# Where six raw loads, a weight sum, the first product of the second phase and a weight block stand: attention and two feed-forward layers on one core

## The chip, the core and the metric

The kernel runs on one core of one Trainium2 chip. The core has a matrix engine (TensorE, PE in the profile; PEld is its weight load), VectorE (DVE), ScalarE (ACT), GpSimd (POOL) and SyncE (SP), which here issues every transfer between HBM and the on-chip memory. The metric is the time of one execution on the device in microseconds; lower is better.

## What is computed

```python
# attention in chunks of 64 keys, per head
scores = scale * q_c @ k_c.T
attn = exp(scores - max) ; attn = attn / (sum(attn) + 1e-9)
x = attn @ v_c                                   # 4608 tokens x 512
# first layer
h = x @ w_in                                     # 512 -> 2048
g = np.maximum(h, 0.0) + np.log1p(np.exp(-np.abs(h)))
y = g @ w_out                                    # 2048 -> 512
# second layer
h = np.maximum(np.maximum(y @ w1, y @ w2), y @ w3)   # 512 -> 768, three times
out = h @ w_out2                                 # 768 -> 512
```

## The kernel before, in words

The 4608 tokens are nine tiles of 512 (`t`), kept feature-major. Each float32 operand is split into a rounded part (`_hi`) and the rest (`_lo`), and a product is three matmuls: hi x hi, lo x hi, hi x lo. Every engine has its own instruction list, in the order in which the code writes it; semaphores hold the lists together, and an instruction that waits holds up all that stands behind it on its engine.

**First phase.** `tile(t)` on each engine runs over 16 blocks `f` of 128 hidden features. TensorE computes `hidden(t, f)` (12 matmuls of 512 columns) and, two blocks later, `output(t, f)` (another 12, into four PSUM banks `y_ps`); between them ScalarE and VectorE compute g of that block and split it (`round_g` on ScalarE, `split_g` on VectorE, L653 and L874). The attention of the next tile is worked in between. The four slices of y of a tile are copied into `stage` (`copy_y`, two on ScalarE, two on VectorE) and stored to HBM (`store_y` on SP); the fourth slice takes the place of the first, so its copy waits for the first one's store.

Beside this, the first phase prepares the second: Strassen's scheme needs for each of nine weight blocks ("quads", 0 to 8) seven matrices, 63 in all, that are weight quarters or sums of them. `combo_at(t, f)` says which of the 63 is made at which place; ScalarE rounds it (`round_combo`, L670), VectorE splits it one block later (`split_combo`), SP stores it to `w_scratch` (`store_combo`, 256 KB). ScalarE's next rounding waits for that store to land. Fourteen of the 63 fall into the last tile, at f = 0 to 13.

**Second phase.** For each tile, `quad(t, q_)` runs over the nine blocks with seven Strassen products each, M1, M2, M5, M6, M3, M7 and, one block later, M4 (`fourth`); a product (`strassen`, L558 to L561) is six matmuls of 256 columns. Blocks 0, 1, 3, 5 and 7 are resident: they are loaded once (`load_resident`), block 0 into `res_qkv`, the others into `res_win`. Blocks 2, 4, 6 and 8 are streamed into the one buffer `slot`, seven transfers of 256 KB each, one for each product, issued when the same product of the streamed block before is done (`load_slot`). The tile's own seven operands (`t_hi`, `t_lo`) come from y by sums (`first_sums`, and two more in `split_tile`), casts on ScalarE (`round_t`) and splits on VectorE (`split_t`). ScalarE copies products out of PSUM (`s1` after M1, `s5` after M5, `u2` after M6, `u3` after M7); VectorE makes the four quarters of the block from them and takes the running maximum (L1023 to L1040; `max_c21` at L1006). TensorE's M1 of a block waits for the maximum of the block two before it, since they share a PSUM bank. At the end of a tile the output stage multiplies by `w_out2`.

`w_out2` is six more blocks of raw weights: SP loads them into three buffers `raw` (`load_weights`, L288), POOL rounds and splits them (L422, L424). The last three loads wait until POOL has freed a buffer.

**The order on SP around the change.** In the last tile: `store_y` at f = 1; at each f the store of the sum of f - 1; at f = 2 the seven loads of block 0 and four of y of tile 0; at f = 8 block 1; behind the tile block 3, block 5, then (when all outputs are done) the seven slot loads of block 2, `store_y` of the last tile, block 7, the six raw loads, the y loads of tile 1, and the slot loads of blocks 4, 6 and 8 (`for c, q_ in enumerate(STREAMED)`). VectorE, behind the tile: first sums, the last `split_g`, `split_tile(0)`, `copy_y` for slices 1 and 3, then the quads. ScalarE: the last `round_g`, seven `round_t` with the copies of slices 0 and 2 in between, then the quads.

On-chip addresses follow from the order of the allocations; `skew_*` and `fill_*` are unused pads between them.

Of the kernel before, what the change touches and what calls it, by code (L numbers as in the profile page):

```python
# [23 lines left out]
P = 128  # L24
# [12 lines left out]
def build(nc, q, k, v, w_in, w_out, w_max, w_out2, out):  # L37
# [23 lines left out]
    with ExitStack() as ctx:  # L61
# [62 lines left out]
        sb("skew_b", [P, 48], into=ph2)  # L124
# [6 lines left out]
        sb("fill_b", [P, 464], into=ph2)  # L131
# [138 lines left out]
        def _(sp):  # L270
# [157 lines left out]
        def _(pe):  # L428
# [73 lines left out]

            def tile(t, first, last, ahead):
# [19 lines left out]
                if last:  # L523
                    output(t, FB - 1, first)
# [19 lines left out]
            def strassen(t, q_, i, ps, opens):  # L544


                if q_ == 0:
                    pe.wait_ge(t_split, 7 * t + i + 1)
                if q_ in STREAMED:
                    pe.wait_ge(slot_loaded[i], 16 * (len(STREAMED) * t + STREAMED.index(q_) + 1))  # L550
                    w = slot[:, i]
                else:
                    if t == 0:
                        pe.wait_ge(res_loaded[q_], 16 * 7)
                    w = resident[q_][:, i]
                for kt in range(2):
                    hi, lo = w[:, 0, P * kt:P * kt + P], w[:, 1, P * kt:P * kt + P]
                    pe.matmul(ps, hi, t_hi[:, i, kt], start=opens and kt == 0, stop=False,  # L558
                              skip_group_check=True)
                    pe.matmul(ps, lo, t_hi[:, i, kt], start=False, stop=False, skip_group_check=True)  # L560
                    mm = pe.matmul(ps, hi, t_lo[:, i, kt], start=False, stop=kt == 1,  # L561
                                   skip_group_check=True)
                mm.then_inc(prod_done[i], 1)

# [4 lines left out]
            def quad(t, q_):  # L569
# [7 lines left out]
                strassen(t, q_, M1, x_ps[b], True)  # L577
# [50 lines left out]
        def _(act):  # L628
# [42 lines left out]

            def tile(t, slot, first, last, ahead):
                for f in range(FB):
# [58 lines left out]
            def round_t(t, i):  # L732
                if t > 0:
                    act.wait_ge(prod_done[i], QUADS * t)
                elif i == 0:
                    act.wait_ge(y_step, KT * (FB * NT - 2))
                if i < 2:
                    for kt in (2 * i, 2 * i + 1):
                        act.wait_ge(y_loaded[kt], 16 * (t + 1))
                if i in (M5, M6, M7, M4):  # L740
                    act.wait_ge({M5: t1_done, M6: t2_done, M7: t3_done, M4: t4_done}[i], t + 1)
                nc.scalar.copy(t_hi[:, i], t_from[i]).then_inc(t_hi_done, 1)

# [13 lines left out]
            def quad(t, q_):  # L757
                n, b = QUADS * t + q_, q_ % 2
                p, j = q_ // J, q_ % J
# [4 lines left out]
                nc.scalar.copy(s1[:, b], x_ps[b]).then_inc(s1_copied, 1)  # L764
                act.wait_ge(prod_done[M5], n + 1)
# [338 lines left out]
```

## Time and profile before

| | |
|---|---|
| three runs | 1442.64, 1444.29, 1447.31 us; median 1444.29 |
| the profiled execution | 1442.55 us, its span 1440.8 us |
| granted clock of TensorE, mean | 0.993 |
| TensorE busy | 1393.0 us |
| VectorE, ScalarE busy | 969.3 us, 727.2 us |
| moved by DMA | 164.72 MB, 114 GB/s over the span |
| first phase ends, second begins | near 872 us |

Times in the views are microseconds from the start of the span. A row of the timeline is one instruction (or a run of the same ones): start, duration, engine, source line, operation, what it writes and reads, and in square brackets how long the engine had been idle and what ended that. Matmuls overlap, so their durations (0.39 us for 512 columns, 0.28 for 256) are longer than their distance. In the view by stretches, a figure such as 20.00 (x90) is an engine's busy time and the number of its instructions that touch the stretch, PEclk is the granted clock (1.00 is 2.4 GHz), and DMA is the busy share of the 16 DMA engines.

### The profile page before, as it was taken

The page shows a single profiled execution, that of the slowest core. Times are in us where ns is not written, and L with a number is a line of the kernel's source. Part 1 is how long each engine was busy: PE and PEld are TensorE (multiplying, and loading weights), DVE is VectorE, ACT ScalarE, POOL GpSimd, SP SyncE. Part 2 cuts the span into 40 slices and gives each one's busy share as a digit, 9 for nine tenths or more (in the row PEclk, how much of TensorE's full clock was granted, in tenths as well). Part 3 has the DMA queues.
Part 4 walks back from the last instruction along what each step waited for, and adds up shares of the span by engine and source line. Part 5 has one row for each costly group of instructions (what it writes and reads, how often), then busy time and mean ns, then how long its engine had stood idle before and what let it go on. Part 6 is the DMA issues. An engine that isn't in the chain of part 4 may idle for free.

```text
span 1440.8 us, 25555 instructions
## 1 busy us (share of the span) xinstructions
PE 1393.0 (97%) x9826; PEld 1214.3 (84%) x9826; DVE 969.3 (67%) x1759; ACT 727.2 (50%) x1394; POOL 82.5 (6%) x82
## 2 busy tenths in 40 slices
PE   5899999999999999999999997899999999999999
PEld 4678888888888888888888786899999999999998
DVE  6887888888888878788886566445445463454633
ACT  4555665656566565666565663233333343333432
POOL 6660000000000000000000002100000000000000
PEclk9999999999999999999999999899999999999999
DMA  7322122112121121212201446735545454454532
GB/s 240 114 93 74 48 86 79 55 59 89 55 93 67 59 96 44 104 59 67 82 29 67 140 143 231 233 125 161 168 140 182 130 172 147 159 165 146 162 125 88
DMA packets 89689, 164.72 MB, mean 114 GB/s; under 512 B 9952, under 2 KB 9952, under 8 KB 89568
## 3 DMA queue, kind: packets, MB, share of 16 engines
q1 hardware_dynamic: 89568, 163.09, 34.4%
q8 instruction: 78, 1.28, 0.4%
q14 instruction: 43, 0.35, 0.1%
HBM read 127.66 MB, written 35.39 MB: 113 GB/s over the span
## 4 chain that ended last, share of the span: by engine, by line
PE 78%; DVE 12%; ACT 3%; DMA 3%; issue 2%; SPq 1%; POOL 0%; DVEq 0%; POOLq 0%; ACTq 0%
PE pair L431 17%; PE pair L432 16%; PE pair L433 16%; PE pair L560 9%; PE pair L558 9%; PE pair L561 9%; DVE gsum L941 2%; DVE expo L936 2%; DVE probs_t L862 2%; DVE gsum L944 2%; ACT g_hi L653 1%; PE pair L473 1%; DVE g_lo L874 1%; PE pair L445 1%; DMA w_scratch<-combo 1%
## 5 line engine op out<-in xcount | busy, mean ns | idle before, releaser
L431 PE MATMUL pair<-x_hi,win_hi 128*128 128x512 f32 x576 | 229.1, 398 | 3.7 <-DVE gsum L944 3.7
L431 PE MATMUL pair<-g_hi,wout_hi 128*128 128x512 f32 x576 | 224.4, 390 | 2.3 <-DVE g_lo L874 2.3
L432 PE MATMUL pair<-x_hi,win_lo 128*128 128x512 f32 x576 | 225.2, 391 | 0.0
L433 PE MATMUL pair<-x_lo,win_hi 128*128 128x512 f32 x576 | 225.2, 391 | 0.0
L432 PE MATMUL pair<-g_hi,wout_lo 128*128 128x512 f32 x576 | 224.1, 389 | 0.0
L433 PE MATMUL pair<-g_lo,wout_hi 128*128 128x512 f32 x576 | 224.0, 389 | 0.0
L653 ACT CAST g_hi<-gsum 128x512 fp32r<-128x512 f32 x144 | 89.4, 621 | 239.8 <-DVE gsum L944 231.4
L874 DVE TENSOR_TENSOR g_lo<-gsum,g_hi 128x512 fp32r<-128x512 f32 x144 | 103.4, 718 | 81.3 <-ACT g_hi L653 81.3
L558 PE MATMUL pair<-t_hi,slot 128*128 128x256 f32 x504 | 141.6, 281 | 13.7 <-DMA slot<-w_scratch 13.7
L936 DVE SCALAR_TENSOR_TENSOR expo<-gsum,expo 128x512 f32<-128x512 f32 x144 | 102.0, 708 | 61.3 <-ACT gsum L692 60.1
L560 PE MATMUL pair<-t_hi,slot 128*128 128x256 f32 x504 | 141.9, 282 | 0.0
L561 PE MATMUL pair<-t_lo,slot 128*128 128x256 f32 x504 | 141.5, 281 | 0.0
L560 PE MATMUL pair<-t_hi,res_win 128*128 128x256 f32 x504 | 141.0, 280 | 0.0
L561 PE MATMUL pair<-t_lo,res_win 128*128 128x256 f32 x504 | 140.6, 279 | 0.0
L558 PE MATMUL pair<-t_hi,res_win 128*128 128x256 f32 x504 | 140.5, 279 | 0.0
L431 PEld LDWEIGHTS pair<-x_hi,win_hi 128*128 128x128 f32 x576 | 108.6, 189 | 28.6 <-DVE gsum L944 4.7
L431 PEld LDWEIGHTS pair<-g_hi,wout_hi 128*128 128x128 f32 x576 | 108.1, 188 | 26.0 <-DVE g_lo L874 3.5
L433 PEld LDWEIGHTS pair<-x_lo,win_hi 128*128 128x128 f32 x576 | 108.6, 189 | 23.0
L433 PEld LDWEIGHTS pair<-g_lo,wout_hi 128*128 128x128 f32 x576 | 108.1, 188 | 22.4
L432 PEld LDWEIGHTS pair<-g_hi,wout_lo 128*128 128x128 f32 x576 | 108.2, 188 | 22.3
L432 PEld LDWEIGHTS pair<-x_hi,win_lo 128*128 128x128 f32 x576 | 108.7, 189 | 21.6
L685 ACT ACTIVATE expo<-pair 128x512 f32<-128x512 f32 x144 | 85.8, 596 | 56.6 <-PE pair L433 56.5
(106 smaller groups left out, 2685.8 us busy)
## 6 DMA issues: line engine op xcount, KB each, us to landing
slot<-w_scratch SPq DMA_DIRECT2D x252, 256.0 KB, 3.3
w_scratch<-combo SPq DMA_DIRECT2D x63, 256.0 KB, 2.0
q_sb<-q_dram SPq DMA_DIRECT2D x36, 256.0 KB, 2.9
k_sb<-k_dram SPq DMA_DIRECT2D x36, 256.0 KB, 3.2
v_sb<-v_dram SPq DMA_DIRECT2D x36, 256.0 KB, 3.4
y_scratch<-stage SPq DMA_DIRECT2D x36, 256.0 KB, 2.3
y_raw<-y_scratch SPq DMA_DIRECT2D x36, 256.0 KB, 3.8
out_dram<-stage SPq DMA_DIRECT2D x36, 256.0 KB, 2.0
```

Source lines behind the costliest of these rows:

```text
L431: pe.matmul(ps, w_hi, x_hi_, start=start, stop=False)
L432: pe.matmul(ps, w_lo, x_hi_, start=False, stop=False)
L433: return pe.matmul(ps, w_hi, x_lo_, start=False, stop=stop)
L558: pe.matmul(ps, hi, t_hi[:, i, kt], start=opens and kt == 0, stop=False, skip_group_check=True)
L560: pe.matmul(ps, lo, t_hi[:, i, kt], start=False, stop=False, skip_group_check=True)
L561: mm = pe.matmul(ps, hi, t_lo[:, i, kt], start=False, stop=kt == 1, skip_group_check=True)
L653: nc.scalar.copy(g_hi[:, f % 2], gsum[:, f % 2]).then_inc(g_hi_done, 1)
L685: nc.scalar.activation(expo[:, f % 2], h_ps[f % 2], ACT.Abs).then_inc(abs_done, 1)
L862: step = nc.vector.transpose(probs_t[to, :, :, q_], src[:, :, :, l])
L874: nc.vector.tensor_tensor(g_lo[:, f % 2], gsum[:, f % 2], g_hi[:, f % 2].bitcast(F32), ALU.subtract).then_inc(g_split, 1)
L936: nc.vector.scalar_tensor_tensor(out=expo[:, b], in0=gsum[:, b], scalar=1.0, in1=expo[:, b], op0=ALU.subtract, op1=ALU.subtract).then_inc( ...
L941: nc.vector.tensor_tensor(gsum[:, b], logs[:], expo[:, b], ALU.subtract)\
```

## The change

What it does, part by part.

- `combo_at`: the last tile makes no weight sum at f = 1; the others move one f later, the last to f = 14.
- SP issues three raw loads instead of six ahead of the tile loop, and the other three behind the slot loads of block 6 (`c == 1`) of the first tile.
- TensorE computes M1 of block 0 of the first tile ahead of the last output of the first phase. For that, `first_sums(0)` stands at f = 8 of the last tile on VectorE and `split_t(0, 0)` at its end, and the first three `round_t` at f = 12, 13 and 14 on ScalarE, waiting for outputs 0 to 6.
- ScalarE, behind the tile: one `round_t`, the copy of y slice 0, the copy of M1 (`copy_first`), three more `round_t`, and the copy of slice 2 behind block 0. VectorE: the copy of slice 1 where it was, the copy of slice 3 behind block 0.
- `split_tile`: the sum for M6 stands ahead of the second and third split.
- Pad `skew_b` 48 to 16 elements, `fill_b` 464 to 496: `res_qkv`, `y_raw`, `t_sum`, `s1`, `u2` and `u3` lie 128 bytes lower, the rest where it was.

```diff
-        sb("skew_b", [P, 48], into=ph2)
+        sb("skew_b", [P, 16], into=ph2)
...
-        sb("fill_b", [P, 464], into=ph2)
+        sb("fill_b", [P, 496], into=ph2)
...
-            if t == NT - 1 and 0 <= f < 14:
-                return 7 * (NT - 2) + f
+            if t == NT - 1 and f in (0, *range(2, 15)):
+                return 7 * (NT - 2) + max(f - 1, 0)
...
             load_resident(7)
-            for i in range(N1, len(blocks)):
+            for i in range(N1, N1 + RAW):
                 load_weights(i)
...
+                    if t == 0 and c == 1:
+                        for i in range(N1 + RAW, len(blocks)):
+                            load_weights(i)
...
                 if last:
+                    pe.wait_ge(g_done, FB * NT - 1)
+                    strassen(0, 0, M1, x_ps[0], True)
                     output(t, FB - 1, first)
...
-                strassen(t, q_, M1, x_ps[b], True)
+                if n > 0:
+                    strassen(t, q_, M1, x_ps[b], True)
...
+            def round_t(t, i):
+                if t > 0:
+                    act.wait_ge(prod_done[i], QUADS * t)
+                elif i == 0:
+                    act.wait_ge(y_step, KT * (FB * (NT - 1) + 7))
...
+                    if last and f in (12, 13, 14):
+                        round_t(0, f - 12)
...
-            for i in range(7):
+            round_t(0, 3)
+            copy_last_y(0)
+            copy_first(0, 0)
+            for i in range(4, 7):
                 round_t(0, i)
-                if i in (1, 3):
-                    d = i - 1
-                    act.wait_ge(y_step, KT * (FB * NT - 1) + d + 1)
-                    nc.scalar.copy(stage[:, Y_SLOT[d]], y_ps[d]).then_inc(y_copied[0], 1)
             for t in range(NT):
                 for q_ in range(QUADS):
                     quad(t, q_)
+                    if t == 0 and q_ == 0:
+                        copy_last_y(2)
...
+            def split_tile(t):
+                if t > 0:
+                    split_t(t, 0)
+                dve.wait_ge(t_split, 7 * t + 1)
+                nc.vector.tensor_tensor(B11, B22, t_sum[:], ALU.subtract).then_inc(t2_done, 1)
+                split_t(t, 1)
+                split_t(t, 2)
...
+                    if last and f == 8:
+                        first_sums(0)
+                    if last and f == FB - 1:
+                        split_t(0, 0)
...
-            first_sums(0)
             split_g(NT - 1, FB - 1)
             split_tile(0)
-            copy_y(NT - 1)
+            copy_y(NT - 1, 1)
             for t in range(NT):
                 for q_ in range(QUADS):
                     quad(t, q_)
+                    if t == 0 and q_ == 0:
+                        copy_y(NT - 1, 3)
```

How the instructions then stand, at three places. SP's list from `store_y` at f = 1 of the last tile on, before (L295 stores y, L303 a weight sum, L314 loads a resident block, L308 y, L299 raw weights for the sums):

```order
L295 DMA y_scratch<-stage 128x512 x4
L303 DMA w_scratch<-combo 128x512 x2
L314 DMA res_qkv<-w_scratch 128x512 x7
L308 DMA y_raw<-y_scratch 128x512 x4
L303 DMA w_scratch<-combo 128x512 x4
L299 DMA pair_raw<-w_max_dram 128x512 x2
```

And now:

```order
L295 DMA y_scratch<-stage 128x512 x4
L303 DMA w_scratch<-combo 128x512
L314 DMA res_qkv<-w_scratch 128x512 x7
L308 DMA y_raw<-y_scratch 128x512 x4
L303 DMA w_scratch<-combo 128x512 x5
L299 DMA pair_raw<-w_max_dram 128x512 x2
```

One store has moved from ahead of the eleven loads to behind them.

SP's list from the loads of block 1 to the slot loads of the first tile, before (L318 loads a product of a streamed block, L288 raw weights):

```order
L314 DMA res_win<-w_scratch 128x512 x7
L303 DMA w_scratch<-combo 128x512 x6
L314 DMA res_win<-w_scratch 128x512 x14
L318 DMA slot<-w_scratch 128x512 x7
L295 DMA y_scratch<-stage 128x512 x4
L314 DMA res_win<-w_scratch 128x512 x7
L288 DMA raw<-w_out_dram 128x512 x6
L308 DMA y_raw<-y_scratch 128x512 x4
L318 DMA slot<-w_scratch 128x512 x28
```

And now:

```order
L314 DMA res_win<-w_scratch 128x512 x7
L303 DMA w_scratch<-combo 128x512 x7
L314 DMA res_win<-w_scratch 128x512 x14
L318 DMA slot<-w_scratch 128x512 x7
L295 DMA y_scratch<-stage 128x512 x4
L314 DMA res_win<-w_scratch 128x512 x7
L288 DMA raw<-w_out_dram 128x512 x3
L308 DMA y_raw<-y_scratch 128x512 x4
L318 DMA slot<-w_scratch 128x512 x14
L288 DMA raw<-w_out_dram 128x512 x3
L318 DMA slot<-w_scratch 128x512 x14
```

A seventh store stands ahead of blocks 3 and 5, and three raw loads have moved into the middle of the slot loads.

VectorE's list from the last splits of tile 0 to the first maximum of the lower left quarter, before (L882 copies a y slice, L1023, L1028 and L1037 make quarters of a block, L1032 and L1040 take maxima, L1006 is `max_c21`):

```order
L980 TENSOR_TENSOR t_lo<-t_sum,t_hi 128x512
L882 COPY stage<-pair 128x512 x2
L1023 TENSOR_TENSOR best<-pair,s 128x256
L1028 TENSOR_TENSOR best<-pair,u 128x256
L1037 TENSOR_TENSOR best<-u,s 128x256
L1023 TENSOR_TENSOR left<-pair,s 128x256
L1028 TENSOR_TENSOR left<-pair,u 128x256
L1032 TENSOR_TENSOR best<-best,left 128x512
L1037 TENSOR_TENSOR right<-u,s 128x256
L1040 TENSOR_TENSOR best<-best,right 128x256
L1023 TENSOR_TENSOR left<-pair,s 128x256
L1006 TENSOR_TENSOR best<-pair,best 128x256
```

And now (the same operations have other line numbers):

```order
L900 COPY stage<-pair 128x512
L1051 TENSOR_TENSOR best<-pair,s 128x256
L1056 TENSOR_TENSOR best<-pair,u 128x256
L1065 TENSOR_TENSOR best<-u,s 128x256
L900 COPY stage<-pair 128x512
L1051 TENSOR_TENSOR left<-pair,s 128x256
L1056 TENSOR_TENSOR left<-pair,u 128x256
L1060 TENSOR_TENSOR best<-best,left 128x512
L1065 TENSOR_TENSOR right<-u,s 128x256
L1068 TENSOR_TENSOR best<-best,right 128x256
L1051 TENSOR_TENSOR left<-pair,s 128x256
L1034 TENSOR_TENSOR best<-pair,best 128x256
```

The second copy of a y slice, the one that waits for a store, has moved behind the three steps of block 0; it still stands ahead of block 1 and of the first maximum.

## Rows read from the trace of the kernel before

**Rows 1.** Page, part 1: busy us, share of the span, instructions

```profile
PE 1393.0 (97%) x9826; PEld 1214.3 (84%) x9826; DVE 969.3 (67%) x1759; ACT 727.2 (50%) x1394; POOL 82.5 (6%) x82
```

**Rows 2.** Timeline of TensorE around the start of block 4

```profile
892.38 0.28 PE L561 MATMUL pair<-t_lo,res_win 128*128 128x256 f32 x1
906.31 0.55 PE L558 MATMUL pair<-t_hi,slot 128*128 128x256 f32 x1 [13.66 <-DMA slot<-w_scratch]
...
910.92 0.28 PE L558 MATMUL pair<-t_hi,slot 128*128 128x256 f32 x1
```

**Rows 3.** Timeline of SP's issues, end of the first phase and start of the second

```profile
794.77 3.23 SPq L314 DMA_DIRECT2D res_qkv<-w_scratch  x7
...
858.70 7.79 SPq L314 DMA_DIRECT2D res_win<-w_scratch  x14
872.49 3.17 SPq L318 DMA_DIRECT2D slot<-w_scratch  x7
875.70 7.69 SPq L295 DMA_DIRECT2D y_scratch<-stage  x4
883.49 3.25 SPq L314 DMA_DIRECT2D res_win<-w_scratch  x7
886.78 12.67 SPq L288 DMA_DIRECT2D raw<-w_out_dram  x6
```

**Rows 4.** Instructions of line L314, 780 to 915: issue to landing

```profile
DMA to landing us min/median/max: 2.7/4.3/5.8
```

**Rows 5.** Chain that ended last, in order of time: start, us, what

```profile
800.00 6.22 DMA w_scratch<-combo
...
875.70 6.56 DMA y_scratch<-stage
```

**Rows 6.** Timeline of TensorE early in the last tile of the first phase

```profile
808.01 0.50 PE L431 MATMUL pair<-g_hi,wout_hi 128*128 128x512 f32 x1 [1.60 <-DVE g_lo L874]
...
811.29 0.50 PE L431 MATMUL pair<-x_hi,win_hi 128*128 128x512 f32 x1 [0.23 <-DVE gsum L944]
...
811.63 0.40 PE L432 MATMUL pair<-x_hi,win_lo 128*128 128x512 f32 x1
...
811.87 0.39 PE L433 MATMUL pair<-x_lo,win_hi 128*128 128x512 f32 x1
```

**Rows 7.** Timeline of TensorE around the end of the first phase

```profile
869.40 0.50 PE L431 MATMUL pair<-g_hi,wout_hi 128*128 128x512 f32 x1 [0.69 <-DVE g_lo L874]
...
875.98 0.39 PE L558 MATMUL pair<-t_hi,res_qkv 128*128 128x256 f32 x1 [1.45 <-ACT s L764]
```

**Rows 8.** Timeline of VectorE, blocks 0 to 3 of the first tile

```profile
882.36 0.69 DVE L882 COPY stage<-pair 128x512 f32<-128x512 f32 x1 [5.21 <-DMA y_scratch<-stage]
...
883.96 0.42 DVE L1023 TENSOR_TENSOR left<-pair,s 128x256 f32<-128x256 f32 x1
...
886.57 0.42 DVE L1006 TENSOR_TENSOR best<-pair,best 128x256 f32<-128x256 f32 x1
...
893.09 1.51 DVE L1037 TENSOR_TENSOR best<-u,s 128x256 f32<-128x256 f32 x1 [0.66 <-ACT u L777]
```

**Rows 9.** View by stretches: us, PE, PEld, DVE, ACT, POOL, PEclk, DMA, GB/s

```profile
820.00:840.00 20.00, 20.00 (x90) 16.54 (x89) 11.55 (x20) 13.07 (x24) 0.00 (x0) 1.00 0.45 152
...
862.00:870.00 8.00, 7.31 (x33) 5.74 (x32) 5.32 (x9) 4.78 (x8) 0.00 (x0) 1.00 1.01 351
874.00:882.00 8.00, 6.55 (x57) 6.35 (x56) 2.83 (x5) 4.25 (x12) 0.00 (x0) 1.00 0.93 320
...
903.00:909.00 6.00, 2.69 (x12) 2.72 (x13) 0.00 (x0) 0.37 (x1) 1.70 (x2) 0.50 1.03 377
```

**Rows 10.** View by stretches, TensorE alone: us, PE busy, PEclk, DMA, GB/s

```profile
878.21:892.15 13.94, 13.94 (x125) 1.00 0.82 293
...
954.20:993.80 39.60, 39.60 (x339) 1.00 0.56 176
```

**Rows 11.** Timeline of TensorE inside block 0 of the second tile

```profile
953.07 0.31 PE L558 MATMUL pair<-t_hi,res_qkv 128*128 128x256 f32 x1
```

More of the change, by code:

```diff
@@ L501, in output, with strassen @@
                             g_hi[:, f % 2], g_lo[:, f % 2], f == 0, f == FB - 1).then_inc(y_step, 1)
+            def strassen(t, q_, i, ps, opens):
+                if q_ == 0:
+                    pe.wait_ge(t_split, 7 * t + i + 1)
+                if q_ in STREAMED:
+                    pe.wait_ge(slot_loaded[i], 16 * (len(STREAMED) * t + STREAMED.index(q_) + 1))
+                    w = slot[:, i]
+                else:
+                    if t == 0:
+                        pe.wait_ge(res_loaded[q_], 16 * 7)
+                    w = resident[q_][:, i]
+                for kt in range(2):
+                    hi, lo = w[:, 0, P * kt:P * kt + P], w[:, 1, P * kt:P * kt + P]
+                    pe.matmul(ps, hi, t_hi[:, i, kt], start=opens and kt == 0, stop=False,
+                              skip_group_check=True)
+                    pe.matmul(ps, lo, t_hi[:, i, kt], start=False, stop=False, skip_group_check=True)
+                    mm = pe.matmul(ps, hi, t_lo[:, i, kt], start=False, stop=kt == 1,
+                                   skip_group_check=True)
+                mm.then_inc(prod_done[i], 1)
             def tile(t, first, last, ahead):
@@ L542, in _ @@
             tile(NT - 1, False, True, False)
[L544 to L563, printed above, removed]
             def fourth(t, q_):
@@ L670, in round_combo @@
                 nc.scalar.copy(combo[:, 0], src).then_inc(combo_hi_done, 1)
+            def round_t(t, i):
[3 more added lines that the diff above has]
+                    act.wait_ge(y_step, KT * (FB * (NT - 1) + 7))
+                if i < 2:
+                    for kt in (2 * i, 2 * i + 1):
+                        act.wait_ge(y_loaded[kt], 16 * (t + 1))
+                if i in (M5, M6, M7, M4):
+                    act.wait_ge({M5: t1_done, M6: t2_done, M7: t3_done, M4: t4_done}[i], t + 1)
+                nc.scalar.copy(t_hi[:, i], t_from[i]).then_inc(t_hi_done, 1)
             def tile(t, slot, first, last, ahead):
@@ L755, in round_m, with copy_first @@
                 nc.scalar.copy(m_hi[:, m], best[p % 2][:, m % 2]).then_inc(m_hi_done, 1)
-            def quad(t, q_):
+            def copy_first(t, q_):
                 n, b = QUADS * t + q_, q_ % 2
-                p, j = q_ // J, q_ % J
                 t0, q0 = earlier(t, q_)
@@ L764, in quad @@
                 nc.scalar.copy(s1[:, b], x_ps[b]).then_inc(s1_copied, 1)
+            def quad(t, q_):
+                n, b = QUADS * t + q_, q_ % 2
+                p, j = q_ // J, q_ % J
+                t0, q0 = earlier(t, q_)
+                if n > 0:
+                    copy_first(t, q_)
                 act.wait_ge(prod_done[M5], n + 1)
@@ L875, in split_g, with copy_y @@
                                         ALU.subtract).then_inc(g_split, 1)
-            def copy_y(t):
-                for d in (1, 3):
-                    dve.wait_ge(y_step, KT * (FB * t + FB - 1) + d + 1)
-                    if d == 3:
-                        dve.wait_ge(y_stored[0], 16 * (2 * t + 1))
-                    nc.vector.tensor_copy(stage[:, Y_SLOT[d]], y_ps[d]).then_inc(y_copied[1], 1)
+            def copy_y(t, d):
+                dve.wait_ge(y_step, KT * (FB * t + FB - 1) + d + 1)
+                if d == 3:
+                    dve.wait_ge(y_stored[0], 16 * (2 * t + 1))
+                nc.vector.tensor_copy(stage[:, Y_SLOT[d]], y_ps[d]).then_inc(y_copied[1], 1)
             def split_combo(k):
```

61 lines of the change are left out of this document (26 added, 35 removed).

## The prediction

> **What bounds the kernel.** I read the page first: TensorE is busy for 97% of the span [rows 1], so only its idle time and the spacing of its matmuls can be won. Then the timeline of TensorE, for its longest wait: the last product of block 3 starts at 892.38, the first of block 4 at 906.31, after 13.66 us of waiting for a load of `slot` [rows 2]. The stall costs twice. In the stretch 903 to 909 the granted clock is 0.50, the lower of its two levels (1.2 GHz) [rows 9]: the 21 matmuls from 906.31 to 910.92 take 4.61 us, where 21 at the 113 ns of the stretch before [rows 10] take 2.4. Together they are 16 of 1442.6 us.
>
> Who makes the load late is read on SP, the one queue that issues transfers [rows 3]. Seven loads for block 2 go out from 872.49, the y stores from 875.70, resident block 7 from 883.49, and six raw loads from 886.78, for 12.67 us, because three of them wait for POOL. Only then come the y loads and the slot loads. Further back, the y store issued at 875.70 needs 6.56 us to land [rows 5], since it queues behind the seven slot loads. VectorE sits on that landing for 5.21 us, and the maximum that TensorE needs before block 3 comes at 886.57 [rows 8].
>
> Smaller idle times of TensorE around the end of the first phase: 1.60 and 0.23 us early in the last tile [rows 6], 0.69 us before the last output and 1.45 us inside block 0 [rows 7].
>
> **The change part by part.** All sums are against the profiled execution, 1442.55 us (span 1440.8 and 1.75 around it). The median of the runs shown is 1.74 us above it.
>
> *No weight sum at f = 1.* The 1.60 us has this chain: the store of a weight sum issued at 800.00 lands after 6.22 us [rows 5], behind the eleven loads that SP issues from 794.77 on [rows 3]; ScalarE waits for it, so g and its split come late. Without a sum at f = 1 SP has no store to wait for between that of f = 0 and these loads, so they go out earlier, and the next store, split where it is split now, finds the queue nearly drained. Both idle times (1.83 us) go, and 0.2 us of wider spacing right behind them (0.24 us from 811.63 to 811.87 [rows 6], against 0.227 in a quiet stretch: 88 whole matmuls in 20 us [rows 9]): **2.0 us**, bounds 0 and 2.3. What it costs: the sums end one f later, 24 matmuls at 0.227, so the fourteen resident loads behind the last store start near 864.2 instead of 858.70 [rows 3]. That is 5.5 us of cover lost, and it is paid below.
>
> *First sums, three casts and one split moved into the tile; M1 ahead of the last output.* Two VectorE sums, three ScalarE casts and a split go where those engines idle; TensorE waits for neither of them between 812 and 868. M1, six matmuls, covers the 0.69 us wait for g_lo, and `copy_first` now stands ahead of three casts, so M6 does not wait 1.45 us for it [rows 7]. TensorE then enters block 2 some 2.6 us earlier and could enter block 3 near 885.1. This gain I count at **zero**, since the next two waits swallow it. If that cover is gone the loss cannot exceed the same 2.6 us.
>
> *The new wait in block 3.* VectorE runs block 0 first and then the copy of the last y slice, which still waits for the first y store. That store is now behind fourteen resident and seven slot loads that start at 864.2. In two stretches of full queue the rate is 351 and 320 GB/s [rows 9], 0.75 to 0.82 us for 256 KB; the shortest time from issue to landing is 2.7 us [rows 4]. 864.2 + 2.7 + 21 x 0.79 is 883.5; with 0.75 it is 882.7, and with a first latency of 4 us (what the 9.8 us from 872.49 to the landing at 882.26 leave beside seven steps) and 0.82 it is 885.4. I take **884.1** for the landing, 1.8 us later than now. From there to the end of the maximum it is 4.7 us now, with 0.9 for block 0 in it, between the copy's end and 883.96 [rows 8]: 3.8 us. Block 3 starts near 888.0 and TensorE idles some 2.9 us (1.4 to 4.1). So the earlier start saves nothing by itself: it moves the wait.
>
> *Three raw loads instead of six ahead of the slot loads.* SP's issues, counted from the store's landing T: the resident loads at T + 1.2 (882.26 to 883.49), seven of them 3.3 us, three raw 1.4, four y 1.9, so slot loads at T + 7.8, with no wait for POOL left. The landing is set by the transfers: seven, three, four and the first slot load are fifteen, 1.2 + 2.7 + 14 x 0.79 + 0.1 for the semaphore, T + 15.1; the ends are 14.5 and 16.8 by the same bounds. Block 4 starts at **899.2** instead of 906.31 (897.2 to 902.2): **7.1 us** gained (4.1 to 9.1). TensorE still waits there for about 6.4 us, as block 3 ends near 892.8.
>
> The Trainium skill, "DMA: Bandwidth & Descriptors" (Where 436 GB/s comes from), says that the HBM side, some 358 GB/s per core, binds such transfers. By that estimate a transfer takes 0.73 us, block 4 starts some 3 us earlier and the whole takes about 1432 us. Rows 9 show less, so 0.79 stays.
>
> *The clock.* Now 2.2 us are lost at the lower level. With idle times of about 3 and 6.4 us close together it may not fall (2.2 us more) or stay low longer (3 us less): I take no change.
>
> *The other three raw loads behind block 6.* SP waits for nothing there, as POOL has long split the first three, and the output stage wants them later than they can be split. But POOL now works beside busy blocks; a VectorE step beside it took 1.51 us instead of 0.42 [rows 8]. 0 to 1.5 us lost; I take **0.3**, since TensorE waits on VectorE only through the block before.
>
> *Block 0 at 64 bytes.* `res_qkv`, y and four work tiles move by 128 bytes; no instruction is added. No row shows an address at work, so I cost it at 0; rivals 1 and 4 bound it on both sides.
>
> Sum: 2.0 + 7.1 - 0.3 = 8.8 us off, 1433.8 by the profiled run, 1435.5 by the median. **Forecast 1435**, its own range 1430 to 1440.
>
> **The rivals.**
>
> 1. *The move narrows TensorE's spacing: 1423.* Strassen products run at one of two spacings. 125 matmuls touch 13.94 us of the first tile, two of them cut by an edge: 113 ns each; 339 touch 39.60 us of the second: 117.5 [rows 10]. In block 0 of the second tile a product starts late once (0.31 instead of 0.28 us at 953.07 [rows 11]), and such starts switch the spacing, which the later blocks keep. If block 0 at another offset hands on the short one, blocks 1 to 8 of eight tiles gain: 378 matmuls less 30 of block 0 and 6 in the output stage, 342 x 8 x 4.2 ns = 11.5 us. For it: the first tile stays short up to block 3. Against it: both spacings occur at the same addresses, so the time of arrival decides too. By the Trainium skill, "SBUF — State Buffer" (Who interferes with whom), TensorE never waits on another's access, so no spacing should hang on a place; no row here shows what sets it.
>
> 2. *The y store does not wait for the queue: 1431.* If it landed as fast as in a quiet queue, block 3 would have no wait, and only the 37 transfers from 864.2 on would set block 4: 864.2 + 2.7 + 36 x 0.79 = 895.3, 11 us gained there. Against it: 6.56 us now [rows 5].
>
> 3. *Within the noise: 1442.* The clock falls at the wait in block 3 and stays low through block 4 (3 us), POOL takes its 1.5 us and the queue runs at its slow end: 2.0 + 4.1 - 3 - 1.5 = 1.6 us gained.
>
> 4. *Slower: 1452.* The moved block brings a spacing as wide as the one behind a wait in the first phase, 0.24 instead of 0.227 us [rows 6, 9]: some 10 ns over the short one, 123 ns for Strassen products instead of 117.5, over 9 x 378 matmuls 17 to 19 us lost against 8.8 gained. It decides from 3.9 ns a matmul on (8.8 + 4.3 us over 3402). Against it: in the first phase that width fades within ten matmuls.
>
> **How the numbers follow.** Forecast 0.50, rival 1 0.27, rival 2 0.06, rival 3 0.10, rival 4 0.07. About 0.3% (4.3 us) is what a measurement of this kernel can tell from no change. Faster are the forecast but for the top of its range and rivals 1 and 2: 0.81; same 0.12; slower 0.07. The range reaches down to rival 1: 1420 to 1441.
>
> **What would show it.** Right: no wait of TensorE early in the last tile; M1 ahead of the last output, without a gap; a wait of 1.4 to 4.1 us at block 3 for the maximum; a wait for `slot` at block 4 of 5 to 8 us; three raw loads between slot loads; 117.5 ns from the second tile on. Wrong: no wait at block 3 (the store was not late), a slot wait above 10 us (the queue is slower than rows 9), or 113 or 123 ns in the second tile.

## The result, and the profile after

The changed kernel takes **1423.62 us** (median of four runs, 1421.74 to 1424.84), the kernel before 1444.81 in the same comparison: a ratio of 0.9852, 95% interval 0.9831 to 0.9872, some 21 us. The forecast was 1435 with a range of 1420 to 1441: the time lies near the low end of the range, the direction was right, and the 9.3 us forecast are less than half of the gain. Rival 1 had 1423.

Where did the time go? The profiled executions are compared at one matmul that both have: the last one ahead of an attention product in the eighth tile of the first phase. Up to it the profiled execution of after is the later one, by 3.6 us. That is no effect of the change: over the profiles shown below this matmul comes anywhere from 717.7 to 723.1, and e2, which has the instructions of before, has it at 721.3. From there on, three rows of TensorE's timeline are enough: this matmul, and the first matmul of the second and of the third tile (start, duration, engine, line, operation). Before:

```profile
717.84 0.39 PE L433 MATMUL pair<-g_lo,wout_hi 128*128 128x512 f32 x1
...
950.25 0.28 PE L558 MATMUL pair<-t_hi,res_qkv 128*128 128x256 f32 x1
...
1011.16 0.28 PE L558 MATMUL pair<-t_hi,res_qkv 128*128 128x256 f32 x1
```

After:

```profile
721.43 0.39 PE L436 MATMUL pair<-g_lo,wout_hi 128*128 128x512 f32 x1
...
942.60 0.28 PE L520 MATMUL pair<-t_hi,res_qkv 128*128 128x256 f32 x1
...
1002.00 0.28 PE L520 MATMUL pair<-t_hi,res_qkv 128*128 128x256 f32 x1
```

The **transition** (first to second row) took 232.4 us and takes 221.2: 11.2 gained. A **tile** (second to third row) took 60.91 and takes 59.40, and so it is in all eight tiles: 8 x 1.51 = 12.1 gained. 11.2 + 12.1 - 3.6 is the 19.7 us between the two spans.

*The tiles.* The view by stretches, TensorE alone, over 30 us in the middle of the second tile (us, PE busy and instructions that touch the stretch, granted clock, DMA share, GB/s), before:

```profile
960.25:990.25 30.00, 30.00 (x257) 1.00 0.59 185
```

After:

```profile
952.60:982.60 30.00, 30.00 (x267) 1.00 0.62 188
```

The same time at the same full clock holds ten matmuls more, two of each count being cut by an edge: 117.6 ns each before, 113.2 after. It is the narrow one of the two spacings of [rows 10], now in each of tiles 1 to 8 from inside block 0 to the last block.

*The transition.* TensorE's waits from 790 to 940 (what waits, for what, us, times, longest) are two, where five stood [rows 2, 6, 7]:

```profile
PE pair L520 <- DMA slot<-w_scratch: 4.3, 1, 4.3
PE pair L520 <- DVE best L1034: 1.8, 1, 1.8
```

On TensorE's timeline they are the starts of blocks 3 and 4:

```profile
888.14 0.38 PE L520 MATMUL pair<-t_hi,res_win 128*128 128x256 f32 x1 [1.77 <-DVE best L1034]
...
899.22 0.36 PE L520 MATMUL pair<-t_hi,slot 128*128 128x256 f32 x1 [4.33 <-DMA slot<-w_scratch]
```

And this is what made them, in the chain that ended last (start, us, what), 840 to 905:

```profile
876.59 7.79 DMA y_scratch<-stage
884.48 0.70 DVE stage L900
885.19 0.32 SPq L295
...
892.54 6.54 DMA slot<-w_scratch
899.22 0.36 PE pair L520
```

The first y store needs 7.79 us now, 6.56 before [rows 5]; VectorE's copy follows it, SP goes through its list from 885.19 to 892.54 without waiting for POOL, and the slot load lands 6.54 us later. SP's own rows (start, us, issues) show why the store is slow: the fourteen resident loads start so late that the seven slot loads come right behind them.

```profile
865.27 6.99 SPq L314 DMA_DIRECT2D res_win<-w_scratch  x14
873.37 3.18 SPq L318 DMA_DIRECT2D slot<-w_scratch  x7
876.59 8.92 SPq L295 DMA_DIRECT2D y_scratch<-stage  x4
885.61 3.25 SPq L314 DMA_DIRECT2D res_win<-w_scratch  x7
888.91 1.54 SPq L288 DMA_DIRECT2D raw<-w_out_dram  x3
890.62 1.88 SPq L308 DMA_DIRECT2D y_raw<-y_scratch  x4
892.54 17.27 SPq L318 DMA_DIRECT2D slot<-w_scratch  x14
```

The queue's rate in that time, and the clock behind the two waits, in the view by stretches (us, PE, PEld, DVE, ACT, POOL, granted clock, DMA share, GB/s):

```profile
865.27:884.38 19.11, 19.11 (x137) 17.84 (x136) 10.06 (x17) 9.39 (x22) 0.00 (x0) 1.00 0.94 342
889.30:892.70 3.40, 3.40 (x18) 3.40 (x17) 1.10 (x3) 1.21 (x3) 0.00 (x0) 0.50 0.99 345
899.50:903.00 3.50, 3.50 (x19) 3.50 (x18) 0.42 (x1) 0.37 (x1) 1.68 (x2) 0.51 0.95 327
```

The clock falls to its lower level (1.2 GHz) twice, behind each wait, where it fell once before [rows 9]. The first fall costs nothing, because TensorE waits for the slot load right after it.

### The profile page after: what moved, and what is told of

It is laid out like the page before. It is cut to its first block, busy times and chain, and to the rows that moved or that the text cites. A ratio compares the mean times of both kernels' runs of the same rounds, so it can differ in the third digit from the quotient of the medians.

```text
span 1421.1 us, 25572 instructions
## 1 busy us (share of the span) xinstructions
PE 1385.0 (97%) x9826; PEld 1207.0 (85%) x9826; DVE 972.0 (68%) x1759; ACT 730.1 (51%) x1394; POOL 83.1 (6%) x82
## 4 chain that ended last, share of the span: by engine, by line
PE 79%; DVE 13%; ACT 3%; issue 2%; DMA 2%; SPq 1%; DVEq 0%
PE pair L434 17%; PE pair L436 17%; PE pair L435 17%; PE pair L520 9%; PE pair L523 9%; PE pair L522 9%; DVE gsum L991 2%; DVE probs_t L881 2%; DVE expo L986 2%; DVE gsum L994 2%; ACT g_hi L659 1%; PE pair L476 1%; DVE g_lo L893 1%; PE pair L448 1%; DVE row_sum L858 1%
## 5 line engine op out<-in xcount | busy, mean ns | idle before, releaser
L520 PE MATMUL pair<-t_hi,slot 128*128 128x256 f32 x504 | 140.2, 278 | 4.3 <-DMA slot<-w_scratch 4.3
L522 PE MATMUL pair<-t_hi,slot 128*128 128x256 f32 x504 | 140.0, 278 | 0.0
```

## The experiments

In the table, "transition" and "tile" are the two distances above, read in each run's own profile; the offsets are those of the weight blocks in a 512-byte line of on-chip memory, in bytes; "(one)" is a single run, the other medians are of four. The runs were timed in four comparisons, in which the median of the kernel before lay between 1444.44 and 1446.23.

| run | block 0 | 1, 3, 5, 7 | streamed | transition | tile | median us |
|---|---|---|---|---|---|---|
| before | 192 | 192 | 192 | 232.4 | 60.91 | 1444.81 |
| after | 64 | 192 | 192 | 221.2 | 59.40 | 1423.62 |
| e1 | 192 | 192 | 192 | 220.5 | 60.91 | 1432.65 |
| e2 (before, pads) | 64 | 192 | 192 | 234.6 | 59.40 | 1436.27 |
| e3 | 64 | 192 | 192 | 222.1 | 59.40 | 1421.15 |
| e8 | 64 | 64 | 64 | 220.3 | 60.91 | 1433.25 |
| a128 | 128 | 192 | 192 | 222.8 | 60.99 | 1438.26 (one) |
| e10 | 192 | 192 | 192 | 222.0 | 60.91 | 1436.09 |
| e11 | 64 | 192 | 192 | 223.0 | 59.40 | 1423.56 |
| s1 | 192 | 64 | 64 | 222.7 | 59.43 | 1424.05 (one) |
| s2 | 64 | 64 | 192 | 221.2 | 59.40 | 1424.21 (one) |
| s3 | 192 | 192 | 64 | 220.4 | 59.61 | 1422.31 (one) |
| e4 (sum at f = 1) | 64 | 192 | 192 | 221.8 | 59.40 | 1423.38 |
| e5 (before, raw split) | 192 | 192 | 192 | 223.8 | 60.91 | 1435.71 |
| e6 (store first) | 64 | 192 | 192 | 218.4 | 59.51 | 1421.55 |
| e7 (block 4 first) | 64 | 192 | 192 | 218.5 | 59.51 | 1417.45 |
| e9 (queue by need) | 64 | 192 | 192 | 219.5 | 59.51 | 1420.44 |
| e12 (wait by block) | 64 | 192 | 192 | 211.5 | 59.40 | 1411.39 |

A median hangs on the first 720 us as well, which differ by up to 5.4 us between executions; transition and tile don't. The transition itself varies too: the ten runs that share the list of after in it (after, e1, e3, e8, e10, e11, a128, s1 to s3) lie between 220.3 and 223.0, mean 221.6. Part of that is the spacing again: from block 4 to the last block of the first tile, 210 matmuls, five of the ten run at 113 ns (e1, e8, s1 to s3) and five at 118, a difference of some 0.8 us.

### Is it the place of block 0?

**e1**, the changed kernel with the pads as before:

```diff
-        sb("skew_b", [P, 16], into=ph2)
+        sb("skew_b", [P, 48], into=ph2)
...
-        sb("fill_b", [P, 496], into=ph2)
+        sb("fill_b", [P, 464], into=ph2)
```

> The changed kernel with the two pads as before (48 and 464), so block 0, y and the work tiles lie where they lay; everything else as changed. Address theory: in the second tile M3's late start switches the spacing to 113 ns and M7's late start switches it back to 118, as in the kernel before; blocks 1 to 8 of tiles 1 to 8 run at 117.8 ns; each tile from its first to its last Strassen matmul takes 43.7 us instead of 42.2; 12 us over the changed kernel, near 1435.6 us. Rival theory (the spacing came from the new order of the sums and splits, or from the moment at which the second tile begins): 113.8 ns stays and the time is 1423.6 us. In both the waits at blocks 3 and 4 of the first tile stay near 2.1 and 4.6 us.

**e2**, the kernel before with the opposite edit alone:

> The kernel before with nothing but the two pads changed (16 and 496). Address theory: tiles 1 to 8 run at 113.8 ns, 12 us under the kernel before, near 1432.8 us; the transition between the phases as before, with 13.7 us of waiting at block 4. Rival theory (order or moment of arrival): 117.8 ns and 1444.8 us.

**e3**, block 0 alone at 64, y and the copies where they were:

```diff
         res_qkv = sb("res_qkv", [P, 7, 2, HALF], F32R, into=ph2)
+        sb("skew_d", [P, 32], into=ph2)
...
-        sb("fill_b", [P, 496], into=ph2)
+        sb("fill_b", [P, 464], into=ph2)
```

> The changed kernel with block 0 alone at 64 bytes: a pad of 32 elements behind it puts y, the sums and the copies s1, u2 and u3 back where they were before. If the place of the weights that TensorE reads decides: 113.8 ns in tiles 1 to 8 and 1423.6 us. If the place of what VectorE and ScalarE write decides (by when the semaphore of u2 or s5 arrives): 117.8 ns and 1435.6 us.

e1, the same 30 us:

```profile
949.34:979.34 30.00, 30.00 (x257) 1.00 0.60 185
```

e2:

```profile
965.95:995.95 30.00, 30.00 (x267) 1.00 0.60 189
```

e3:

```profile
950.46:980.46 30.00, 30.00 (x267) 1.00 0.62 189
```

The pads alone carry the tiles' gain, in either kernel, and e3 shows that it is the place of the weights that TensorE reads, not of what VectorE and ScalarE write. e1 is 0.9918 of before (0.9902 to 0.9935), e2 0.9936 (0.9922 to 0.9951), e3 0.9837 (0.9823 to 0.9852). Within a comparison the medians agree with the 12.1 only roughly: e1 less e3 is 11.5, e10 less e11 (below) 12.5, before less e2 9.1. e1 came 3.0 us under the 1435.6 expected. e2 was to come to 1432.8 and is 3.5 us short of it; its profiled execution lost 2.2 us in the transition, 1.5 of them in waits (19.1 against 17.6), and 0.6 in one tile that went back to the wide spacing halfway (59.99).

### Why does the place of one block set the spacing of the others?

My first theory, from rival 1, was that late starts inside block 0 switch the spacing and that the place only shifts them by a few ns. A late start is a product whose second matmul follows the first by clearly more than 118 ns; the numbers given for M3 and M7 are that distance. **e10** (block 0 at 192) and **e11** (at 64) take the late start of M7 away:

```diff
                 if n > 0:
                     strassen(t, q_, M1, x_ps[b], True)
+                if t > 0 and q_ == 1:
+                    pe.wait_ge(u2_copied, n)
+                    strassen(t, 0, M7, x_ps[0], False)
...
-                pe.wait_ge(u2_copied, n + 1)
-                strassen(t, q_, M7, x_ps[b], False)
+                if t == 0 or q_ > 0:
+                    pe.wait_ge(u2_copied, n + 1)
+                    strassen(t, q_, M7, x_ps[b], False)
```

> The changed kernel with block 0 back at 192 bytes, and in tiles 1 to 8 M7 of block 0 moved behind M1 of block 1, so that it no longer starts late; M3 of block 0 does. Theory of late starts (M3's, with 150 ns to the next matmul, switches to 113 ns; M7's, with 135, switched back): 113 ns from M3 of block 0 on, 59.4 us a tile, 12 us under the run with the address put back, near 1421 us. Rival (the place of block 0 itself makes the other blocks' spacing): 117.8 ns and 1432.6 us.

> The changed kernel (block 0 at 64 bytes) with the same move of M7 of block 0 in tiles 1 to 8. Theory of late starts (at this place M3's, with 144 ns, leaves the spacing and M7's, with 124, switches it to 113): without M7's late start 117.8 ns stay through the tile, 60.9 us a tile, near 1435 us. Rival (the place decides): 113.8 ns and 1423.6 us or less.

Both came out the rival's way: 60.91 and 59.40 us a tile. (In e10 M3's gap was 144 ns, not 150, and switched nothing.) The theory fell. TensorE's timeline of e11 in the second tile shows what it had missed:

```profile
946.28 0.28 PE L523 MATMUL pair<-t_lo,res_win 128*128 128x256 f32 x1
946.39 0.28 PE L520 MATMUL pair<-t_hi,res_win 128*128 128x256 f32 x1
946.51 0.28 PE L522 MATMUL pair<-t_hi,res_win 128*128 128x256 f32 x1
946.63 0.28 PE L523 MATMUL pair<-t_lo,res_win 128*128 128x256 f32 x1
946.75 0.28 PE L520 MATMUL pair<-t_hi,res_qkv 128*128 128x256 f32 x1
946.86 0.28 PE L522 MATMUL pair<-t_hi,res_qkv 128*128 128x256 f32 x1
946.97 0.28 PE L523 MATMUL pair<-t_lo,res_qkv 128*128 128x256 f32 x1
```

Without any wait, the spacing goes from 0.12 to 0.115 and 0.11 us where weights of `res_win` (192) are followed by weights of `res_qkv` (64). In e6, e7 and e9 the switch stands likewise at M4 of block 0, behind four products of block 1.

**e8** puts all blocks at 64, **a128** puts block 0 at 128:

```diff
-        sb("skew_a", [P, 48], into=ph2)
+        sb("skew_a", [P, 16], into=ph2)
...
-        sb("fill_a", [P, 208], into=ph2)
+        sb("fill_a", [P, 240], into=ph2)
...
-        sb("skew_c", [P, 48], into=ph2)
+        sb("skew_c", [P, 16], into=ph2)
```

> The changed kernel with all nine weight blocks at 64 bytes of a 512-byte line (the pads ahead of res_win and slot 16 elements instead of 48). If an offset of 64 is what makes the spacing short: block 0 and the last product too, 113 ns throughout, some 1 us less than 1423.6. If it is the step from one offset to the other that matters (block 0 at 64, the others at 192): 117.8 ns come back in tiles 1 to 8 and the time is near 1435 us. Both end with the waits of the first tile as in the changed kernel.

> The changed kernel with block 0 at 128 bytes of a 512-byte line instead of 64 (pads 32 and 480). If the place matters only by shifting late starts by a few ns, the gap at M3 lies between 140 and 150 ns, and the tiles run at one of the two spacings, 59.4 or 60.9 us each, whichever the two late starts leave.

With all at 64, seven of eight tiles stay at 118 ns (one switched inside block 0). At 128 all eight stay wide, with a gap at M3 of 124 ns, outside what was expected. So 64 by itself does not make the spacing short; the step from 192 to 64 might. **s1, s2 and s3** put that step elsewhere, with the pads of e8 and e1 in other combinations (the table has the offsets; the pads also move `best1`, `left`, `right` or `s5`):

> The changed kernel with block 0 at 192 and all the others at 64, the mirror of the change. Step theory (a product whose weights lie at 64 behind one at 192 switches 118 to 113): the switch comes at M1 of block 1, some 36 matmuls into tiles 1 to 8, 59.5 us a tile, near 1422 us. Rival (block 0 has to lie at 64): 117.8 ns, 60.9 us a tile, near 1434 us.

> The changed kernel with blocks 0, 1, 3, 5 and 7 at 64 and only the streamed ones at 192. Step theory: 118 ns through blocks 0 and 1, the switch at M4 of block 1, which follows four products of block 2, some 102 matmuls into the tile; 270 matmuls at 4.4 ns less, 59.7 us a tile, near 1424 us. Rival (block 0 at 64 with its own late starts is what makes it): the switch at M7 of block 0 as in the changed kernel, 59.4 us, or none at all as with all at 64, 60.9 us.

> The changed kernel with blocks 0, 1, 3, 5 and 7 at 192 and only the streamed ones at 64. Step theory: block 0 as in the kernel before (to 113 at M3, back to 118 at M7), 118 through block 1, the switch at M1 of block 2, some 78 matmuls into the tile; 59.6 us a tile, near 1423 us. Rival (block 0 at 64 is what counts): 60.9 us a tile, near 1434 us.

s3, TensorE's timeline at the step, and the stretches of 5.9 us on either side of it:

```profile
949.21 0.28 PE L520 MATMUL pair<-t_hi,res_win 128*128 128x256 f32 x1
949.33 0.28 PE L522 MATMUL pair<-t_hi,res_win 128*128 128x256 f32 x1
949.45 0.28 PE L523 MATMUL pair<-t_lo,res_win 128*128 128x256 f32 x1
949.56 0.28 PE L520 MATMUL pair<-t_hi,slot 128*128 128x256 f32 x1
949.68 0.28 PE L522 MATMUL pair<-t_hi,slot 128*128 128x256 f32 x1
949.79 0.28 PE L523 MATMUL pair<-t_lo,slot 128*128 128x256 f32 x1
949.90 0.28 PE L520 MATMUL pair<-t_hi,slot 128*128 128x256 f32 x1
```

```profile
943.50:949.40 5.90, 5.90 (x52) 1.00 0.46 152
949.60:955.50 5.90, 5.90 (x55) 1.00 0.63 184
```

The switch comes at the first matmul of block 2, where the step theory put it, with block 0 at its old place; a tile takes 59.61 us against 59.6 expected. (Block 0 was expected to run at 113 from M3 to M7; M3's gap was 149 ns and it stayed at 118.) In s1 it comes at M1 of block 1 (59.43 against 59.5). In tiles 1 to 8 s2 does not tell: there the spacing switched at M7's late start in block 0, as in the changed kernel. The first tiles tell more, since a wait can bring 118 back. In s3 each of three steps from 192 to 64 met at 118 (near 880, 889 and 903) is followed by 113 within three matmuls, and s2 goes back to 113 at the first such step after the wait at block 4. No trace has a step from 192 to 64, met at 118 and at the full clock, that left the spacing there. A step the other way does not do it, nor undo it: in e6 the products of block 1 follow block 0 (64 to 192) at 118 ns, and behind the switch all later steps stay at 113.

What stays open: why this step does it; what other pairs of offsets would do, and whether it is a line of 512 or of 256 bytes that counts (64, 128 and 192 lie alike in both); and why in the changed kernel, where M3's gap is 144 ns and M7's 124, the spacing switches at M7, a few products ahead of the step, while 140 and 115 in e6 leave it to the step. The first spacing after a wait is open too: from block 4 on, e1 and e8 have 113 without any step.

### What are the parts of the transition worth?

**e5**, the kernel before with the raw loads split, alone, and **e4**, the changed kernel with the sum at f = 1 back:

```diff
-            for i in range(N1, len(blocks)):
+            for i in range(N1, N1 + RAW):
                 load_weights(i)
...
+                    if t == 0 and c == 1:
+                        for i in range(N1 + RAW, len(blocks)):
+                            load_weights(i)
```

> The kernel before with nothing but three of the six raw loads moved behind the slot loads of block 6. My theory: the first y store lands where it did, the slot loads of block 4 land 14.8 us behind it instead of 23.9, the wait at block 4 shrinks from 13.7 to some 4.6 us and is followed by lower clock as before: 9 us under the kernel before, near 1436 us, spacing 117.8 ns in tiles 1 to 8. Rival: much of the gain needs the other moves (M1 ahead, the skipped sum): less than 6 us.

```diff
-            if t == NT - 1 and f in (0, *range(2, 15)):
-                return 7 * (NT - 2) + max(f - 1, 0)
+            if t == NT - 1 and 0 <= f < 14:
+                return 7 * (NT - 2) + f
```

> The changed kernel with the weight sum at f = 1 of the last tile put back, the others one f earlier. My theory: the waits of 1.6 and 0.2 us early in the last tile come back with 0.2 us of wide spacing behind them (2.0 us lost); the fourteen resident loads start 5.5 us earlier against the outputs, so the first y store lands some 1.5 to 3 us earlier against them and part of the 2.0 comes back at blocks 3 and 4: near 1425 us. Rival: the later resident loads cost what the skipped sum saves, 1423.6 us or less.

e5's transition is 8.6 us shorter than before: the raw split is most of the 10.8 (232.4 less the mean of 221.6). Its ratio is 0.9930 (0.9913 to 0.9947), its wait at block 4 3.7 us against 4.6 expected. TensorE's waits in e4:

```profile
PE pair L520 <- DMA slot<-w_scratch: 5.6, 1, 5.6
PE pair L434 <- DVE g_lo L893: 1.6, 1, 1.6
PE pair L520 <- DVE best L1034: 0.3, 1, 0.3
PE pair L434 <- DVE gsum L994: 0.2, 1, 0.2
```

The 1.8 us early in the last tile are back and the wait at block 3 shrinks from 1.8 to 0.3, because the resident loads are out earlier and the y store lands 6.30 us after its issue. The transition is 221.8, which the ten runs without that sum surround (220.3 to 223.0). Skipping the sum is worth nothing that shows, with e4's four runs spread from 1419.81 to 1427.58; what it saves is paid at block 3.

### Can the waits be removed?

**e6** issues the first y store ahead of the slot loads of block 2:

```diff
-            def store_y(t):
-                for d in range(KT):
+            def store_y(t, which=range(KT)):
+                for d in which:
...
+            store_y(NT - 1, (0,))
             sp.wait_ge(y_step, KT * FB * NT)
             for i in range(7):
                 load_slot(i, STREAMED[0])
-            store_y(NT - 1)
+            store_y(NT - 1, (1, 2, 3))
```

> The changed kernel with one thing moved on SP: the first y store of the last tile stands ahead of the seven slot loads of block 2, not behind them. My theory of the wait at block 3 (VectorE's last y copy waits for this store, which queues behind the loads): the store lands near 4.7 us earlier, the wait of 2.1 us at block 3 goes, block 7 is requested that much earlier, and the first load of block 4 lands 2 to 3 us earlier; the wait at block 4 stays at 2 to 4 us: 1419 to 1421 us. Rival (the wait at block 3 is only the image of a queue that is full anyway): block 4 begins when it did, and the time stays 1423.6 us.

**e7** also issues block 4's loads ahead of block 7's:

```diff
+            for i in range(7):
+                sp.wait_ge(prod_done[i], STREAMED[0] + 1)
+                load_slot(i, STREAMED[1])
             load_resident(7)
...
-                    if t < NT - 1 or c < len(STREAMED) - 1:
+                    if (t > 0 or c > 0) and (t < NT - 1 or c < len(STREAMED) - 1):
```

> As the run with the store first, and the seven loads of block 4 are issued ahead of those of block 7, of the raw weights and of y. My theory (block 4 waits for bandwidth spent on transfers that nobody wants yet): no wait over 1 us in the first tile, no lower clock there, 8 to 10 us under the changed kernel, 1413.5 to 1415.5 us. Rival: the later loads of block 7, of y or of the raw weights become the late ones, with a new wait at block 7 or 6 of several us.

**e9** also sends y and the raw weights behind block 6's loads, and the last raw weights behind block 8's:

```diff
             load_resident(7)
-            for i in range(N1, N1 + RAW):
-                load_weights(i)
...
-                if t < NT - 1:
+                if 0 < t < NT - 1:
                     sp.wait_ge(t_split, 7 * (t + 1))
                     load_y(t + 1)
...
                     if t == 0 and c == 1:
+                        sp.wait_ge(t_split, 7)
+                        load_y(1)
+                        for i in range(N1, N1 + RAW):
+                            load_weights(i)
+                    if t == 0 and c == 2:
                         for i in range(N1 + RAW, len(blocks)):
                             load_weights(i)
```

> As the run with block 4 first, and the first tile's other transfers by the time at which they are wanted: block 7, block 6, y of the second tile, three raw loads, block 8, three raw loads. My theory (the queue is full and each wait of TensorE is the transfer that stands behind others that could come later): the wait of 4.9 us at block 6 goes, no wait over 1 us and no lower clock in the first tile, 5 to 6.5 us under the run with block 4 first, 1411 to 1413 us. Rival: the bytes themselves are too many for the tile, and a wait of 3 to 5 us turns up at block 7, 8 or at the output stage: 1417 us.

**e12** also waits for `w_out2` block by block:

```diff
-                    if t == 0:
-                        pe.wait_ge(weight_split, N1 + MB)
                     for m in range(MB):
+                        if t == 0 and pair[0] == 0:
+                            pe.wait_ge(weight_split, N1 + m + 1)
```

> As the run with the queue by need, and the output stage of the first tile waits for each block of w_out2 by itself, not for all six. My theory (the wait of 6.7 us is for the last of six splits on POOL, each 2 us, which TensorE needs one by one every 1.4 us): the wait goes, with the low clock behind it, 8 us under the run with the queue by need, 1411 to 1414 us. Rival (POOL is slower beside a TensorE that doesn't stand still): waits of 2 to 4 us in sum inside the output stage, 1415 to 1417 us.

All of TensorE's waits from 790 to the first tile's end, of e6, e7, e9 and e12 in turn:

```profile
PE pair L521 <- DMA slot<-w_scratch: 5.2, 1, 5.2
```

```profile
PE pair L524 <- DMA slot<-w_scratch: 4.6, 1, 4.6
```

```profile
PE pair L441 <- POOL w_lo L434: 6.4, 1, 6.4
```

```profile
PE pair L527 <- DMA slot<-w_scratch: 0.6, 1, 0.6
```

e6 loses the wait at block 3, as the store theory says, and its transition is 3.2 us under the mean; the wait at block 4 is 5.2 us, where 2 to 4 were expected. In e7 the wait moved from block 4 to block 6, as its rival had it, and the transition of the profile is no shorter (218.5 after 218.4). What e7 gains stays open: that profile is the slowest of its four runs (1422.67), and the median is 4.1 us under e6's. In e9 the wait moved on to the output stage, and the median, 1420.44, lies above both of its forecasts; no gain over e7 is shown (ratios 0.9823 and 0.9811). In e12 the wait is gone, and the clock with it does not fall; the view by stretches over the whole first tile:

```profile
868.00:931.00 63.00, 62.43 (x463) 58.92 (x462) 42.74 (x73) 25.47 (x61) 13.65 (x12) 1.00 0.80 287
```

e12 is the fastest version: 1411.39 us, 0.9766 of the kernel before (0.9745 to 0.9788), where after is 0.9852 (0.9831 to 0.9872). By the profiles the first three moves shorten the transition by 2.1 us together (221.6 to 219.5), and the fourth, behind which no wait over 0.6 us was left, by 8.0.

## Why the prediction was wrong

- **Block 0 at 64 bytes: the step that failed.** It was costed at 0 because no row showed an address at work, and 117.5 ns were to stay from the second tile on. It is worth 12.1 us in the trace (8 x 1.51), more than the whole forecast, and 113 ns in the second tile is what the prediction named as a sign of being wrong. Rival 1 had the outcome, the place of it in each tile and a price of 11.5, and 0.27 of the chances; that its 1423 was met within 1 us is partly luck, as the term beside it, 8.8, was some 2 us too small. Two arguments held it down, and both were weak. One was that both spacings occur at the same addresses: true, but it says that something switches them, not that the address doesn't. The other was the Trainium skill's rule ("SBUF — State Buffer", Who interferes with whom) that TensorE waits on nobody's access; here nobody else's access is needed, since the spacing hangs on the offset of TensorE's own weights behind its own last ones. The mechanism in rival 1 was incomplete as well: in before and e1 the spacing switches at late starts, but in e11, s1 and s3 it switches at a product that does not start late.
- **Three raw loads instead of six: right.** 7.1 us were forecast at block 4 together with a later store; from the store's landing to the start of block 4 15.1 us were forecast, and it took 14.8 (in the chain, 876.59 + 7.79 to 899.22). The wait left at block 4 was to be 5 to 8 us; it is 4.3, just under, and 6.0 and 6.3 in e1 and e3. The prediction sets a faster rate of transfers aside because rows 9 show less; their last stretch shows more, 377 GB/s. The 0.79 us taken for 256 KB held even so: 342 GB/s over 19.1 us are 0.77. Alone the edit gives 8.6 (e5), where the forecast's own terms give 8.9 without the later store.
- **No sum at f = 1: right in both halves.** The two early waits go, the store's landing pays for it; forecast some 0.2 us net (2.0 less the 1.8 by which the store lands later), measured nothing (e4).
- **The new wait in block 3: right.** Forecast 2.9 us between 1.4 and 4.1, measured 1.8, and 1.3 and 2.1 in e1 and e3. e6 confirms its cause.
- **M1 ahead and the early casts, counted at zero: perhaps too low.** The mean transition of the ten runs is 2.2 us shorter than e5's. That is one profile of e5, whose first tile runs at 118 ns throughout, and by medians e5 (1435.71) lies between e1 and e10 (1432.65 and 1436.09), which have the same spacing; so a gain is not shown. Set against the matmul at 721.43, the store lands 1.5 us earlier than before, where 0.2 were forecast (884.1 less the 2.0 saved): the 21 loads and the store take 19.1 us from 865.27 on, where 19.9 were taken, and they start 0.5 us earlier than forecast (865.27 less 3.6 is 861.7, against 864.2 less 2.0).
- **The clock: close enough.** No change was forecast. It falls twice, but in the stretch that decides it covers 3.4 us of matmuls instead of 4.6 [rows 2, 9]: some 0.6 us gained.
- **POOL beside busy blocks, 0.3 us: not seen.** From block 4's start to the second tile it takes 43.4 us, 43.9 before; the clock accounts for that gain, and nothing is left for POOL. (Both run at 118 ns there.)

With the address at its measured 12.1 the forecast's sum is 20.9 us off, against 21.2 between the medians and 23.3 between the profiles from the common matmul on. So the address is the term that was mis-sized; what is left over is within what two executions differ by.

## What to carry to other kernels

If an engine that is busy for 97% of the time runs at two spacings with the clock at its full level, the difference times all its instructions is the first thing to price, ahead of any wait; give it a chance by what would switch it, and look at the instruction where it switches. In this kernel, putting one group of transfers ahead of another removed one wait on the full queue and left or made one at a later consumer; the waits ended only with the whole list in the order of need, and a last consumer that waits for each block by itself. Compare profiles from an instruction that both have, behind the parts that vary from one execution to the next.

## What the runs showed of the hardware

Back-to-back matmuls of 128 x 128 weights and 256 columns, float32 operands, ran at either 113 or 118 ns at the full granted clock, and kept one or the other for hundreds of matmuls. A product whose weights lie at byte 64 of a 512-byte line behind one at byte 192 switched 118 to 113 in six kernels (e6, e7, e9, e11, s1, s3), in each of tiles 1 to 8; the step from 64 to 192 left 118 in e6, e7 and e9. With all blocks at 192 (before, e1, e5, e10), or block 0 at 128 (a128), none of tiles 1 to 8 held the narrow one to its end. The state is not quite safe: one tile of e2 fell back in the middle, one of e8 switched without a step.
